# Strassen's seven block products in both halves of the last part, with the activations stored in DRAM between them

**Trace summary.** The page is one execution under the profiler, slowest core; times in us unless marked ns, Lnnn a source line. Parts: engine busy times, 40 slices in busy tenths (PEclk is TensorE's granted clock), DMA queues, the critical chain, the costliest instruction groups (busy, mean ns, idle before and its releaser), DMA issues.

```text
span 943.6 us, 17534 instructions
## 1 busy us (share of the span) xinstructions
PE 919.0 (97%) x6337; PEld 797.8 (85%) x6338; DVE 379.5 (40%) x563; ACT 343.6 (36%) x705; POOL 290.6 (31%) x264
## 2 busy tenths in 40 slices
PE   6999999979999989999999999999999999999997
PEld 5888888868888878888888898998998998998986
DVE  4667777589303999803400251121121121221210
ACT  4556556542443433443443461240230330320320
POOL 5587776614444535544432000000000000000000
PEclk9999999989999999999999999999999999999999
DMA  5455555337414687731010140101001001000000
GB/s 157 137 150 152 153 152 151 97 106 234 139 45 128 217 260 243 241 123 44 35 43 23 47 143 24 46 1 56 12 0 56 11 0 56 11 0 22 12 12 22
DMA packets 71857, 83.99 MB, mean 89 GB/s; under 512 B 35792, under 2 KB 48208, under 8 KB 71824
## 3 DMA queue, kind: packets, MB, share of 16 engines
q1 hardware_dynamic: 64176, 65.34, 22.9%
q0 software_dynamic: 3440, 11.27, 3.5%
q10 hardware_dynamic: 4208, 6.93, 2.0%
HBM read 67.51 MB, written 16.00 MB: 89 GB/s over the span
## 4 chain that ended last, share of the span: by engine, by line
PE 88%; issue 4%; SPq 3%; DVE 3%; DMA 1%; ACT 0%; POOL 0%; DVEq 0%; POOLq 0%; ACTq 0%
PE bank L544 23%; PE bank L546 22%; PE bank L545 22%; PE bank L618 4%; PE bank L558 3%; PE bank L572 3%; PE bank L745 2%; PE bank L539 2%; PE bank L599 2%; DVE w_hi L1227 2%; PE bank L723 1%; PE bank L592 1%; SPq L259 1%; PE bank L768 1%; DMA xt<-x_tok,idx 1%
## 5 line engine op out<-in xcount | busy, mean ns | idle before, releaser
L544 PE MATMUL bank<-w_hi,h_hi 128*128 128x512 f32 (+1 forms) x488 | 195.2, 400 | 1.5 <-DVE h_lo L1257 1.5
L546 PE MATMUL bank<-w_hi,h_lo 128*128 128x512 f32 (+1 forms) x488 | 191.2, 392 | 0.0
L545 PE MATMUL bank<-w_lo,h_hi 128*128 128x512 f32 (+1 forms) x488 | 190.7, 391 | 0.0
L545 PE MATMUL bank<-yT_lo,w_hi 128*128 128x384 f32 x384 | 129.2, 337 | 0.0
L544 PE MATMUL bank<-yT_hi,w_hi 128*128 128x384 f32 x384 | 129.2, 336 | 0.0
L546 PE MATMUL bank<-yT_hi,w_lo 128*128 128x384 f32 x384 | 129.2, 336 | 0.0
L527 POOL DMA_INDIRECT out<-stage,ids x18 | 17.3, 963 | 358.8 <-DVE stage L1277 358.8
L503 POOL TENSOR_TENSOR h_lo<-h_raw,h_hi 128x512 fp32r<-128x512 f32 x49 | 73.1, 1513 | 155.4 <-ACT h_hi L955 155.4
L546 PEld LDWEIGHTS bank<-w_hi,h_lo 128*128 128x128 f32 x488 | 91.7, 188 | 21.1
L1270 DVE TENSOR_TENSOR h_lo<-sg,h_hi 128x384 fp32r<-128x384 f32 x96 | 53.1, 558 | 140.1 <-ACT h_hi L1013 140.1
L544 PEld LDWEIGHTS bank<-w_hi,h_hi 128*128 128x128 f32 x488 | 91.7, 188 | 20.1 <-issue 1.9
(11 more groups left out here) (175 smaller groups left out, 1351.3 us busy)
## 6 DMA issues: line engine op xcount, KB each, us to landing
ahead<-in_moe_w SPq DMA_DIRECT2D x56, 512.0 KB, 4.6
y_sorted<-y ACTq DMA_DIRECT2D x25, 256.5 KB, 2.9
yt<-y_sorted SPq DMA_DIRECT2D x18, 256.0 KB, 3.2
qk<-in_k SPq DMA_DIRECT2D x32, 128.0 KB, 2.7
vs<-in_v SPq DMA_DIRECT2D x32, 128.0 KB, 2.3
stage<-in_moe_w SPq DMA_DIRECT2D x8, 512.0 KB, 3.8
x_tok<-xg SPq DMA_DIRECT2D x32, 128.0 KB, 2.3
ahead<-in_moe_w_in SPq DMA_DIRECT2D x8, 512.0 KB, 4.1
```

Source lines behind the costliest of these rows:

```text
L544: mm(o, left_hi, right_hi, start=first, stop=False)
L545: mm(o, left_hi, right_lo, start=False, stop=False)
L546: return mm(o, left_lo, right_hi, start=False, stop=last)
```

**Starting point.**

| | value |
|---|---|
| device time, median of 3 (range) | 947.64 us (944.99 to 949.19) |
| the profiled execution's own time | 945.64 us |
| its span | 943.6 us |
| TensorE matmul busy | 919.0 us, 97% of the span |
| VectorE, ScalarE, GpSimd busy | 40%, 36%, 31% of the span |
| DMA | 83.99 MB, mean 89 GB/s |

**Task.**

```python
def _moe2_setup():
    n_tokens, d_model, d_ff = (2304, 512, 2048)
...
def _moe2_ref(x, w_in, w_out) -> np.ndarray:
    h = x @ w_in
    g = h * (1.0 / (1.0 + np.exp(-h)))
    return (g @ w_out).astype(np.float32)
...
def reference(**kwargs):
...
    attn_out = _attn_ref(**attn_kwargs)
    B, H, S, D = attn_out.shape
    x = np.ascontiguousarray(attn_out.transpose(0, 2, 1, 3)).reshape(B * S, H * D)
    x = _moe_ref(x=x, **moe_kwargs)
    return _moe2_ref(x=x, **moe2_kwargs)
```

**Change tried.** The up half and the down half are each written as 2 x 2 blocks and made with seven block products in place of eight (Strassen's method in the form of Winograd). The tokens are taken in three blocks of 768 (two halves of 384). The up half is a run of 24 steps, each with seven products of 2 x 3 matmuls of 384 columns. Sums and differences of weights and of activations are made on VectorE ahead of the products; the sums of the products are partly made in PSUM, where several products add to the same bank, and partly by a copy (ScalarE) and an addition (VectorE). All tokens go through the up half first. The SiLU's results are stored in DRAM (h2_rows) and loaded again for the down half, in 36 granules of 128 x 1,024 numbers. For each granule VectorE makes four sums, ScalarE casts the seven left operands, VectorE subtracts for the low parts, and TensorE makes 2 x 7 x 3 matmuls of 256 columns. Four granules give two tiles of 128 tokens, which ScalarE and VectorE put together from seven accumulators of 256 columns. The weights of the up half's row groups 4 to 7 and all weights of the down half are loaded, summed and split during the up steps.

The core of the diff; left out are the allocations, the loads of the weights and of the tokens, the transposes of the tokens and their sums (op_sum, op_high, op_low), and the splitting of the weights (left_sums for the weights too, right_sums, job_high, job_low).

```diff
+    SB, HALF_T = 3, 3 * P
+    NF, NS, NQ = FF // (2 * P), N // (2 * P), 4
+    STEPS = SB * NF
+    GRANULES = NS * NQ
...
+    M1, M5, M6, M2, M7, M3, M4 = range(7)
+    UP_WEIGHT = (1, 3, 4, 2, 5, 6, 0)
+    TO_A, TO_B, TO_C = (M1, M6, M7, M4), (M2,), (M5, M3)
+    C11, C22, C12, C21 = range(4)
+    A21, A22, A11, A12, S1, S2, S3, S4 = range(8)
+    T1, T2, T3, T4, B21, B22, B11, B12 = range(8)
+    SLOT_OF = {C11: A11, C22: A22, C12: A21, C21: A12}
+    DOWN = ((1, 6), (4, 1), (5, 2), (3, 0), (0, 3), (2, 4), (6, 5))
+    D_M1, D_M6, D_M7, D_M5, D_M4, D_M2, D_M3 = range(7)
+    GROUPS_OF = ((0, 0), (0, 1), (1, 0), (1, 1), (0, 3), (1, 3), (0, 2), (1, 2))
+    U_EARLY, U_SLOTS = 4, 3
+    JOBS = NF - U_EARLY + NF
...
+    h2_rows = nc.dram_tensor("h2_rows", (NS * NQ * P, 4 * 2 * P), F32, kind="Internal").ap()
...
+        def granule_ops(g):
+            return (up_place(6), in_ops(0), in_ops(1))[g % 3]
+        raw4_flat = raw4[:].rearrange("p l c t -> p (l c t)")
+        raw_a = raw4_flat[:, 0:16 * P].rearrange("p (l n) -> p l n", n=2 * P)
+        raw_third = raw4_flat[:, 16 * P:24 * P].rearrange("p (l n) -> p l n", n=2 * P)
+        raw_t = tail[:, 0:16 * P].rearrange("p (l n) -> p l n", n=2 * P)
+        GRANULE_RING = (w_raw[0], raw_a, raw_t, w_raw[1])
+        def granule_raw(g):
+            if g == 2:
+                return raw_third, ev[:]
...
+        ps_t, ps_t_first = (0, 7), (0, 7, 6, 3, 4, 0, 7, 6)
+        ps_a, ps_b, ps_c = (1, 2), (6, 5), (3, 4)
+        ps_acc = ((0, 7, 6, 1), (2, 4, 5, 3))
+        ACC_AT = ((0, 0), (0, 1), (1, 0), (1, 1), (3, 0), (2, 0), (2, 1))
+        def acc(s, m):
+            which, half = ACC_AT[m]
+            return bank[:, ps_acc[s % 2][which], half * 2 * P:(half + 1) * 2 * P]
+        def acc_pair(s, m):
+            return bank[:, ps_acc[s % 2][ACC_AT[m][0]], :].rearrange("p (a n) -> p a n", a=2)
...
+            def load_left(to, f, done):
+                for l, half in ((A21, 1), (A11, 0)):
+                    cols = slice((half * NF + f) * P, (half * NF + f + 1) * P)
+                    sp.dma_start(to[:, l:l + 2, :].rearrange("p l (c n) -> p (l c) n", n=P),
+                                 w_in[:, cols].rearrange("(c p) n -> p c n", p=P)).then_inc(done, 16)
...
+            def store_h2(n, c):
+                b, f = divmod(n, NF)
+                sp.wait_ge(g_done[c], n + 1)
+                sp.dma_start(h2_out[:, 3 * b:3 * (b + 1), f // 2, SLOT_OF[c], f % 2, :],
+                             act_of[c].rearrange("p (j t) -> p j t", t=P)).then_inc(h2_stored[c], 16)
+            def load_granule(g):
+                s = g // NQ
+                for st in h2_stored:
+                    sp.wait_ge(st, 16 * NF * (s // 3 + 1))
+                if g < 3:
+                    sp.wait_ge(op_lo, 7 * SB)
+                elif g == 3:
+                    sp.wait_ge(job_lo, JOBS - 1)
+                elif g == 6:
+                    sp.wait_ge(job_lo, JOBS)
+                elif g in (4, 5):
+                    sp.wait_ge(granule_lo, g - 3)
+                else:
+                    sp.wait_ge(granule_lo, g - 3)
+                done, _ = granule_sem(g)
+                sp.dma_start(granule_raw(g)[0].rearrange("p l n -> p (l n)"), h2_rows[g * P:(g + 1) * P, :]).then_inc(done, 16)
...
-            def block_up(b):
-                pe.wait_ge(yT_lo_done, BT * (b + 1))
...
-            def block_down(b, j):
-                if isinstance(b, int) and b == 0:
-                    pe.wait_ge(y_moved, T_MAX)
...
-            def ffn_block(b, nxt=True):
-                block_up(b)
-                block_down(b, 0)
-                if nxt:
-                    block_transpose(b + 1, 0)
-                block_down(b, 1)
-                if nxt:
-                    block_transpose(b + 1, 1)
-                    block_transpose(b + 1, 2)
-                block_down(b, 2)
-            ffn_block(0)
-            with pe.Fori(1, NB - 1) as b:
-                ffn_block(b)
...
+            def up_step(n):
+                b, f = divmod(n, NF)
+                w = up_place(f).rearrange("p h (i c n) -> p h i c n", i=7, c=2)
+                for i in range(7):
+                    to = ps_a if i in TO_A else ps_b if i in TO_B else ps_c
+                    o = bank[:, to[n % 2], 0:HALF_T]
+                    if f == 0:
+                        pe.wait_ge(op_lo, 7 * b + i + 1)
+                    if i == M1:
+                        if b == 0 and f < U_EARLY:
+                            pe.wait_ge(u_lo, f + 1)
+                        elif b == 0:
+                            pe.wait_ge(job_lo, f - U_EARLY + 1)
+                        if n >= 2:
+                            pe.wait_ge(g_done[C21], n - 1)
+                    elif i == M5 and n >= 2:
+                        pe.wait_ge(v12_done, n - 1)
+                    elif i == M6:
+                        pe.wait_ge(copied1, n + 1)
+                    elif i == M2 and n >= 2:
+                        pe.wait_ge(v11_done, n - 1)
+                    elif i == M2 and n == 1:
+                        pe.wait_ge(y_moved, T_MAX)
+                    elif i == M7:
+                        pe.wait_ge(copied2, n + 1)
+                    elif i == M3:
+                        pe.wait_ge(copied5, n + 1)
+                    elif i == M4:
+                        pe.wait_ge(v22_done, n + 1)
+                    l = UP_WEIGHT[i]
+                    for c in range(2):
+                        ts = slice(c * HALF_T, (c + 1) * HALF_T)
+                        last = split_mm(o, w[:, 0, l, c, :], w[:, 1, l, c, :], ops[:, i, 0, ts], ops[:, i, 1, ts],
+                                        c == 0 and i in (M1, M5, M2), c == 1, shared=True)
+                    last.then_inc(m_done[i], 1)
+                    if b + 1 < SB and f in (4, 6) and i in (M6, M7):
+                        k = (0 if f == 4 else 4) + (0 if i == M6 else 2)
+                        y_group(b + 1, k)
+                        y_group(b + 1, k + 1)
+            def down_granule(g):
+                s, q = divmod(g, NQ)
+                pe.wait_ge(granule_lo, g + 1)
+                if q == 0 and s == 0:
+                    pe.wait_ge(g_done[C21], STEPS - 1)
+                    pe.wait_ge(v11_done, STEPS - 1)
+                elif q == 0 and s == 1:
+                    pe.wait_ge(g_done[C21], STEPS)
+                    pe.wait_ge(v12_done, STEPS)
+                    pe.wait_ge(v11_done, STEPS)
+                elif q == 0:
+                    pe.wait_ge(o_moved, 2 * (s - 1))
+                a = granule_ops(g).rearrange("p h (l f t) -> p h l f t", l=7, f=2)
+                for fp in range(2):
+                    f = 2 * q + fp
+                    if s == 0:
+                        pe.wait_ge(job_lo, NF - U_EARLY + f + 1)
+                    w = down_place(f).rearrange("p h (l n) -> p h l n", l=7)
+                    for m, (left, right) in enumerate(DOWN):
+                        last = split_mm(acc(s, m), a[:, 0, left, fp, :], a[:, 1, left, fp, :], w[:, 0, right, :], w[:, 1, right, :],
+                                        f == 0 and m in (D_M1, D_M7, D_M4, D_M2), f == NF - 1, shared=True)
+                        if f == NF - 1 and m < D_M3:
+                            last.then_inc(acc_done, 1)
+                last.then_inc(granule_done, 1)
+            for n in range(STEPS):
+                up_step(n)
+            for g in range(GRANULES):
+                down_granule(g)
...
+            def copy_out(n, i, to, at, done, c):
+                act.wait_ge(m_done[i], n + 1)
+                if n:
+                    act.wait_ge(g_done[c], n)
+                nc.scalar.copy(to, bank[:, at[n % 2], 0:HALF_T]).then_inc(done, 1)
+            def silu(n, c, src, ready):
+                act.wait_ge(ready, n + 1)
+                if n:
+                    act.wait_ge(h2_stored[c], 16 * n)
+                nc.scalar.activation(act_of[c], src, ACT.Silu).then_inc(g_done[c], 1)
...
+            def job_high(m):
+                act.wait_ge(job_summed, 4 * (m + 1))
...
+            def granule_high(g):
+                act.wait_ge(granule_summed, 4 * (g + 1))
+                if g == 0:
+                    act.wait_ge(m_done[M4], STEPS - 1)
+                elif g == 1:
+                    act.wait_ge(m_done[M6], STEPS)
+                elif g == 2:
+                    act.wait_ge(m_done[M7], STEPS)
+                else:
+                    act.wait_ge(granule_done, g - 2)
+                loaded, sums_ = granule_raw(g)
+                to = granule_ops(g)[:, 0, :]
+                nc.scalar.copy(to[:, 0:6 * P], loaded[:, A22:A12 + 1, :].rearrange("p l n -> p (l n)")).then_inc(granule_hi, 1)
+                nc.scalar.copy(to[:, 6 * P:14 * P], sums_.rearrange("p l n -> p (l n)")).then_inc(granule_hi, 1)
+            def copy_acc(s):
+                act.wait_ge(acc_done, 6 * s + D_M6 + 1)
+                if s:
+                    act.wait_ge(o_moved, 2 * s)
```

(221 more changed lines are left out.)

337 lines of the change are left out of this document (195 added, 142 removed).

**Effect.** The edit saved 2.6% of the run time.

The changed kernel takes 922.03 us (median of 4, 921.44 to 925.46) against 947.13 us for the kernel before (944.99 to 949.19). The ratio is 0.9743 with a 95% interval of 0.971 to 0.9775: 25.1 us faster. The prediction of 936 us had the direction and half of the size.

The account below looks back on a forecast made before the run. The prediction took TensorE to bound the last part, with the down half held back by a chain over VectorE and ScalarE. Its terms, -25 - 16 + 19 + 10 = -12 us, gave 936 us, from 918 to 950.

Parts of the forecast that it names:

- up half, matmuls: Up half of the last part: from 1,152 to 1,008 matmuls of 384 columns, 201.0 to 175.9 us, 25 us less.
- down half, matmuls: Down half: from 864 matmuls of 512 columns, 197.7 us, to 1,512 of 256, 181.9 us, 16 us less.
- down half, waits for the chain: Down half: sums, cast and subtraction take 5.4 us a granule against 5.05 us of matmuls, which gives back 19 us.
- allowance for all that follows: Last part: 10 us allowed for the first block's start, two block changes, the change to the down half and longer finish.
- TensorE bounded the last part: Last part: TensorE sets the time, busy for all 67.84 us of a 384-token block; alone it would save 41 us.
- the chain's total: Down half: sums, cast and subtraction about 1.5, 1.8 and 2.05 us, together 5.4 us a granule with handovers, plus the additions.
- about 1 us per four granules: Down half: time added by the five additions that end each pair of tiles.
- the 201 us forecast: Length of the whole down half, about 201 us, less the lead at its start.
- strongest counter-case: Down half: the chain takes 5.9 us instead of 5.4, 18 us more, about 953 us; slower was given 0.16.

**Why the prediction was right in direction and too small.**

**The main cause.** The kernel became 25.1 us faster (947.13 to 922.03 us) because TensorE has fewer columns to work through in the last part, the dense layer, which it had bounded alone: 1,008 matmuls of 384 columns in place of 1,152 (0.1745 us each, 25.1 us less) and 1,512 of 256 in place of 864 of 512 (0.120 and 0.229 us each, 181.4 in place of 197.7 us, 16.3 us less). Of these 41.4 us, 13.4 us were lost again in the down half, which took 194.7 us for 181.4 us of matmuls, to a chain over VectorE and ScalarE, and 4.5 us at starts, transitions and the finish. The saving and the chain were shown by runs. With the work of the eighth product given back to the up half alone the up half grew by 23.0 us, for 25.1 us of matmuls (the kernel took 947.35 us, 25.3 us more, but 3.6 us of that arose ahead of the last part). With it given back to the down half alone, 25.9 us of matmuls, the kernel took 933.73 us, only 11.7 us more, because the rest went into time that TensorE had been waiting. With the order of two steps on VectorE turned round, so that it makes the next granule's sums while ScalarE casts, the kernel took 910.22 us and the down half 181.3 us in place of 194.7 us. With a third of the down half's matmuls left out, 60 us of TensorE's work, it still took 920.6 us.

The prediction added up what the matmuls save, what the waits in the down half give back, and a flat allowance of 10 us for all starts, transitions and the longer finish. The budget between the two profiled executions (943.6 and 919.9 us), each measured term from the traces:

| term | predicted | measured |
|---|---|---|
| up half, matmuls | -25 | -25.1 |
| down half, matmuls | -16 | -16.3 |
| down half, waits for the chain | +19 | +13.4 |
| allowance for all that follows | +10 | (+4.5) |
| start of the last part | in the allowance | +1.9 |
| up half, waits and transposes | in the allowance | +1.6 |
| tail after the last matmul | in the allowance | +1.0 |
| sum | -12 | -23.5 (the spans: -23.7) |

The up half's waits and transposes are its length less its matmuls (184.6 - 175.9 = 8.7 us), against the 7.1 us that the kernel before had in both halves (405.8 - 398.7). The start of the last part is no sure cost of the change: the changed kernel and its four variants, whose code up to there is the same, began it between 532.8 and 537.1 us.

**Right: TensorE bounded the last part, and its work falls by 41 us.** The prices of 0.1745, 0.229 and 0.120 us a matmul held to 0.001 us, also the one at 256 columns that had to be drawn from those at 384 and 512. Seven products in place of eight would be an eighth of 197.7 us, 24.7 us, in the down half. The change gets 16.3 us there, because its matmuls are narrower: seven eighths of the 864 would be 756 matmuls of 512 columns, and it makes twice as many of 256. By the price at each width (0.426 ns a column plus 0.011 us) each of the 756 more has 0.011 us that does not depend on its width, about 8.3 us together.

**Right: the down half is bounded by sums, cast and subtraction in a chain.** A granule is one load of 128 x 1,024 stored activations, worth 42 matmuls (5.04 us). For each, VectorE makes four sums, ScalarE casts, and VectorE subtracts before it starts the next sums. The prediction named this chain and its order and gave it 5.4 us a granule; it takes 5.34 us (VectorE 1.55, ScalarE about 1.85, VectorE 1.94 to the start of the next sums). Its 1.5 us for the four sums does not follow from its rows: 558 ns at 384 numbers and 1,225 ns at 1,024 give 0.42 us for one of 256 and 1.7 us for four. One did take 0.42 us, but four took 1.55 us, because each starts before the one ahead of it has ended. Its 1.8 us for the casts needs a second size that its rows do not show (in the same trace ScalarE's cast took 505 ns at 384 numbers and 1,047 ns at 1,024). A float32 operation with two inputs took 420 ns at 256 numbers and 2,021 to 2,025 ns at 1,792. The Trainium skill (VectorE: DVE Perf Modes, section on the TRN2 errata) gives (N + 151) / 0.96 ns for a float32 addition of two tensors, by which an estimate is 424 and 2,024 ns; the trace agrees, also for the subtractions.

**The first step that failed: the chain's total was mis-sized.** The prediction added "about 1 us per four granules" for the five additions that end a pair of tiles. They cost 0.5 us, since ScalarE's next casts run beside them: 2.4 us of additions (766.69 to 769.13 us) take the place of a wait of 1.85 us. With 5.34 in place of 5.4 us a round of four is 21.86 us and not 22.6, and over the eight rounds that follow the first this is 5.9 us (over all nine 6.7 us), most of the difference between the 201 us forecast and the 194.7 us measured.

**The second step that failed: an allowance with no row behind it.** The prediction added 10 us for the start, the block changes, the change of halves and a longer finish. Together they came to 4.5 us (1.9 at the start, 1.6 in the up half, 1.0 at the finish). In the up half the two block changes cost next to nothing: there the longest distance between two matmuls was 0.42 us, 0.25 us above the usual 0.1745 us. Only two distances in the whole up half are longer, 1.9 us in the first step, where TensorE waits for ScalarE's copy of the first product, and 1.2 us in the last, where the addition that TensorE waits for starts on VectorE only when the first granule's subtraction is through. The timeline of the changed kernel (start, length, and in brackets the idle time with its releaser):

```profile
537.33 0.41 PE L712 MATMUL bank<-ops,place 128*128 128x384 f32 x1 [1.60 <-ACT temps L1235]
```

```profile
716.88 0.45 PE L712 MATMUL bank<-ops,place 128*128 128x384 f32 x1 [0.91 <-DVE temps L1602]
```

The gain was 13.1 us more than the 12 us forecast. Of these, 5.6 us lie in the chain's total (19 less 13.4) and 5.5 us in the allowance (10 less 4.5); 1.4 us are the difference between the medians (25.1 us) and the two profiled executions (23.7 us), and of the last 0.6 us 0.4 us were saved by the matmuls beyond the 41 us forecast, and the rest is rounding. Both mis-sized terms erred the same way, so nothing cancelled. The time of 922.03 us was inside the range of 918 to 950 us, at twice the forecast gain.

**The strongest counter-case did not come.** The prediction's strongest way to no gain had the chain at 5.9 us a granule (about 953 us in all, which lay outside its own range of 918 to 950 us) "through handovers or slower additions". Handovers between VectorE and ScalarE were 0.02 to 0.04 us each, and VectorE's operations ran at the rates of the kernel before (on the line through its 558 and 1,225 ns), although 115 to 160 GB/s now move by DMA beside them.

**What to carry to other kernels.**

Fewer products with narrower matmuls save less than the count says: price the matmul at its new width, then ask what feeds each one. Where a helper engine's program has "wait for another engine's result" ahead of work that does not need it, the round trip is a chain, and the sum of its parts (not the busy time of either engine, here 4.0 and 1.9 us a granule against 5.04 us of matmuls) is to be compared with the bounding engine's time; exchanging two steps on VectorE was worth 13.4 us of the down half here. And an allowance for transitions belongs in the range, not in the sum, unless a row gives it.

**What the runs showed of the hardware.**

When a third of the down half's matmuls was left out, TensorE stood idle for 41 of 165 us. From the last matmul of one granule to the first of the next it took 2.0 to 2.5 us from start to start, or 0.5 to 1.0 us where the granule before had run in part at the lower clock. The granted clock over this stretch fell to a mean of 0.90; over the same stretch of the changed kernel, with at most 0.83 us between the starts of two matmuls, it stayed at 1.00. The granted clock knows two levels, 1.2 and 2.4 GHz, so part of the stretch ran at the lower one, and the matmuls show it: in the timeline of this run they come 0.213 us apart here, in place of 0.120 us.

```profile
751.33 0.41 PE L1056 MATMUL bank<-place 128*128 128x256 f32 x1
751.54 0.41 PE L1054 MATMUL bank<-place 128*128 128x256 f32 x1
```

This did not change the pace of the down half: VectorE's subtractions for four granules came 21.85 us apart, as at the full clock (21.86 us).
